# Low parts of the third pass's weight pieces made on GpSimd instead of VectorE

**Trace summary.** One profiled execution on the slowest core, in us unless ns is written; L12 is line 12 of the kernel. 1 busy time (PEld: TensorE's weight loads), 2 busy tenths in 40 slices (PEclk: granted clock), 3 DMA queues, 4 the chain that ended last, 5 costly groups with the idle time before them and its releaser, 6 DMA issues. The chain is left out here.

```text
span 968.7 us, 14634 instructions
## 1 busy us (share of the span) xinstructions
PE 959.1 (99%) x5497; PEld 853.3 (88%) x5497; DVE 527.4 (54%) x1548; ACT 286.8 (30%) x682; POOL 53.9 (6%) x86
## 2 busy tenths in 40 slices
PE   9999999999999999999999899999999999999998
PEld 6777798999999999999898789999999999999997
DVE  5888788766769523546838928737214422222221
ACT  6888641111124212122323322222113311111111
POOL 0010000000000000103103104011000000000000
PEclk9999999999999999999999999999999999999999
DMA  9970032102306520431716705513235503311300
GB/s 258 274 188 13 2 109 82 66 17 82 126 7 201 175 80 19 147 98 49 239 35 200 239 1 162 149 49 128 84 110 164 161 2 98 98 53 46 98 33 33
DMA packets 83928, 101.16 MB, mean 104 GB/s; under 512 B 27761, under 2 KB 50769, under 8 KB 83858
## 3 DMA queue, kind: packets, MB, share of 16 engines
q1 hardware_dynamic: 77682, 85.74, 29.5%
q0 software_dynamic: 3200, 9.45, 3.2%
q10 hardware_dynamic: 2976, 5.03, 1.5%
HBM read 67.17 MB, written 33.03 MB: 103 GB/s over the span
## 5 line engine op out<-in xcount | busy, mean ns | idle before, releaser
L803 DVE SCALAR_TENSOR_TENSOR hl<-pair_bank,hh 128x384 fp32r<-128x384 f32 x192 | 106.5, 555 | 369.6 <-ACT hh L554 369.1
L554 ACT ACTIVATE hh<-pair_bank 128x384 fp32r<-128x384 f32 x192 | 94.2, 491 | 589.0 <-PE pair_bank L1233 589.0
L1231 PE MATMUL pair_bank<-uh,w1h 128*128 128x384 f32 x768 | 260.6, 339 | 1.7 <-DVE ul L798 1.7
L1233 PE MATMUL pair_bank<-uh,w1l 128*128 128x384 f32 x768 | 259.2, 338 | 0.0
L1232 PE MATMUL pair_bank<-ul,w1h 128*128 128x384 f32 x768 | 258.2, 336 | 0.0
L1253 PE MATMUL bank<-w2h,hh 128*128 128x512 f32 x576 | 225.6, 392 | 2.2 <-DVE hl L803 2.1
L1255 PE MATMUL bank<-w2h,hl 128*128 128x512 f32 x576 | 227.7, 395 | 0.0
L1254 PE MATMUL bank<-w2l,hh 128*128 128x512 f32 x576 | 227.2, 394 | 0.0
L1231 PEld LDWEIGHTS pair_bank<-uh,w1h 128*128 128x128 f32 x768 | 144.6, 188 | 11.1 <-DVE ul L798 2.6
L1232 PEld LDWEIGHTS pair_bank<-ul,w1h 128*128 128x128 f32 x768 | 144.4, 188 | 7.2
L1233 PEld LDWEIGHTS pair_bank<-uh,w1l 128*128 128x128 f32 x768 | 144.1, 188 | 0.0
(11 more groups left out here) (112 smaller groups left out, 717.8 us busy)
## 6 DMA issues: line engine op xcount, KB each, us to landing
wraw<-w SPq DMA_DIRECT2D x64, 256.0 KB, 3.7
half<-res SPq DMA_DIRECT2D x36, 256.0 KB, 2.2
res<-half SPq DMA_DIRECT2D x12, 768.0 KB, 5.9
u_in<-un_t SPq DMA_DIRECT2D x48, 192.0 KB, 4.0
u_t<-acts SPq DMA_DIRECT2D x4, 1152.0 KB, 5.3
u_in<-u_t SPq DMA_DIRECT2D x6, 768.0 KB, 5.8
mixed<-res SPq DMA_DIRECT2D x18, 256.0 KB, 2.3
x<-mixed POOLq DMA_DIRECT2D x24, 192.0 KB, 5.1
```

Of the source, the lines that this page charges most:

```text
L554: nc.scalar.activation(hh[:, s % 2, :], hid_bank[s % 2][:, 0:GT], ACT.Relu).then_inc(s_hh, 1)
L803: nc.vector.scalar_tensor_tensor(hl[:, s % 2, :], hid_bank[s % 2][:, 0:GT], 0.0, hh[:, s % 2, :].bitcast(f32), ALU.max, ALU.subtract).then ...
L1231: mm(dst, w1h[:, f, c, :], uh[i][:, c, :], start=(c == 0), stop=False)
L1233: ins = mm(dst, w1l[:, f, c, :], uh[i][:, c, :], start=False, stop=(c == CT - 1))
```

**Starting point.**

- median of 3 runs: 970.51 us (969.66 to 973.11)
- profiled execution, its own time: 970.57 us
- span of the profiled execution: 968.7 us
- TensorE (PE) matmul busy: 959.1 us, 99%
- VectorE (DVE) busy: 527.4 us, 54%
- ScalarE (ACT) busy: 286.8 us, 30%
- GpSimd (POOL) busy: 53.9 us, 6%
- granted TensorE clock: 1.0 of full speed

**Reference program.**

```python
x = attention(q, k, v)                              # (4, 576, 512)
u = x + ((x.T @ U) @ V).T                           # first block
x = u + np.maximum(u @ w1_0, 0) @ w2_0
u = x + np.real(np.fft.fft(np.fft.fft(x, axis=1), axis=2))   # second block
un = (u - mean(u)) / np.sqrt(var(u) + 1e-6)
out = u + np.maximum(un @ w1_1, 0) @ w2_1
```

**Modification.** The third pass's 16 low parts are made by GpSimd: pieces 0 to 7 between its additions for the second batch (index 1), pieces 8 to 15 behind the issue of the third batch's loads. VectorE makes only those of the second and fourth pass, beside its part of the first.

```diff
+THIRD_AT = ((0, 1), (2, 3), (4, 5, 6, 7))
...
+            def third_weight_low(i):
+
+                n, (w, f) = 2 * PP + i, PIECES[i]
+                high, low = ((w1h[:, f, :, :].rearrange("p c n -> p (c n)"),
+                              w1l[:, f, :, :].rearrange("p c n -> p (c n)")) if w == 0
+                             else (w2h[:, f, :], w2l[:, f, :]))
+                pool.wait_ge(s_whigh, n + 1)
+                nc.gpsimd.tensor_tensor(low, wraw[:, n % RING, :], high.bitcast(f32),
+                                        ALU.subtract).then_inc(s_wsplit, 1)
+
...
             for b in range(BATCH):
                 load_x2(b)
+                if b == 2:
+                    for i in range(8, PP):
+                        third_weight_low(i)
                 for t in range(GROUPS):
                     second_tokens(b, t)
                     keep_u2(b, t)
+                    for i in THIRD_AT[t] if b == 1 else ():
+                        third_weight_low(i)
...
-                    for i in pieces_at(j) if q < PASSES else ():
+                    for i in pieces_at(j) if q in (1, 3) else ():
                         weight_low(PP * q + i)
```

**After the run.** Run time went up by 0.72%.

The change made the kernel slower: 977.7 us (977.29 to 978.07) against 970.41 us, ratio 1.0072, 95% interval 1.0059 to 1.0085. That is 7.3 us, outside the predicted range of 968.8 to 974.5 us.

The account below looks back on a forecast made before the run. TensorE was taken as never far from busy, so only its waits around the second-to-third pass boundary could move the time. Sum: 970.5 + 1.0 = 971.5 us, range 968.8 to 974.5.

Parts of the forecast that it names:

- Slower VectorE operations beside GpSimd's may add some tenths: VectorE operations running beside GpSimd's subtractions: they may become slower, adding some tenths of a us.
- Where the time would be lost through the raw buffers: Second-to-third pass boundary: GpSimd frees piece 13's buffer late, activation chunk ready at 544 to 545 us, TensorE waits 1.2 to 2.4 longer.
- the sum: Whole kernel: 970.5 us before plus 1.0 us for the change gives 971.5 us.
- The earlier pieces would land about in time: Raw weight pieces ahead of the late ones: their loads land about in time, no size given.
- VectorE's lag would take over the delay: Behind 557 us: VectorE's lag absorbs the delay, less 1.2 us saved on pieces 14 and 15; 0 to 1.3 us remain.
- The relief of VectorE: 16 subtractions of about 0.6 us leave VectorE; first TensorE wait and VectorE's later lag each shrink by about 1.2 us.
- The way named for a slower outcome: Each group of four pieces: ScalarE waits for loads in three or four steps, 1.5 us each; 976 us, slower chance 0.11.

**Why the prediction was wrong.**

**The main cause.** The change costs 7.3 us (977.7 against 970.4 us), mostly because GpSimd's subtractions read SBUF: as long as one runs, and often to the end of a row of them, VectorE's operations with two inputs in SBUF and its tensor_scalar stand still. With GpSimd's operations cut to 8 of 512 columns and all else of the change kept, the kernel took 972.3 us, so their length is worth 5.4 us by the medians, 6.6 us by the ratios, 3.8 us between the profiled executions. With VectorE's work unchanged and 16 idle subtractions on GpSimd, it took 984.4 us; with memsets in their place 972.8 us. The Trainium skill's page "SBUF — State Buffer", section "Who interferes with whom", says that a VectorE instruction with two SBUF inputs contends with a GpSimd instruction that reads SBUF and not with one that only writes, and that tensor_scalar can contend as well. The runs agree: 6.57 us for a subtraction of 0.67 us beside idle subtractions, 0.67 us beside memsets, and 3.68 us for a tensor_scalar of 0.17 us beside memsets.

**"Slower VectorE operations beside GpSimd's may add some tenths": the step that failed.** No row stood behind this size. In the first half of the exchange of the weight pieces (pieces 0 to 7) three operations took 1.80, 3.50 and 2.96 us instead of 0.42, 0.42 and 0.17 us; with the first eight pieces alone on GpSimd the kernel took 973.2 us, 2.8 us over the kernel before. In the second half the low part of an activation chunk took 5.06 us instead of 0.55. The clue was in the trace of before, where the second VectorE addition here took 0.86 us beside a GpSimd addition, against 0.41 us in the trace after, where none ran beside it:

```profile
515.30 0.42 DVE L939 TENSOR_TENSOR x<-x,dif 96x257 f32<-96x257 f32 x1
515.65 0.86 DVE L940 TENSOR_TENSOR x<-x,tot 96x255 f32<-96x255 f32 x1
```

```profile
515.35 0.87 POOL L444 TENSOR_TENSOR x<-x,tot 96x257 f32<-96x257 f32 x1 [0.66 <-DVE tot L936]
```

The change adds 20 us of such GpSimd operations to the 5.5 us that were there for the second batch.

**Where the time would be lost through the raw buffers: right in its path, low in its size.** The prediction had GpSimd stand behind its x2 loads, free the buffer of piece 13 late, and the activation chunk behind it be ready at 544 to 545 us. It was ready at 546.77 us, in a trace that was by then 1.95 us behind that of before, so at 544.8 us on the clock of the kernel before; the load that ScalarE waited for was that of piece 12, for 4.86 us, and piece 13 had landed by the time it was through. The prediction made 1.2 to 2.4 us of this for TensorE; its own times, with the 0.5 us of the low part, give 1.7 to 2.7 us (544.5 to 545.5 against 542.8), and behind 557 us 0.5 to 1.5 us instead of 0 to 1.3. TensorE's first matmul on that chunk came at 547.52 us, 2.7 us later than before on the same clock. With GpSimd's operations shortened this path was left nearly alone, and the kernel was 1.9 us slower than before by the medians and 0.4 us by the ratio (interval -1.2 to +1.9 us); the sum had +1.0.

**The earlier pieces would land about in time: right.** ScalarE waited 0.24 and 0.72 us for two of them.

**VectorE's lag would take over the delay behind the first step of the third pass (step 96), less 1.2 us for two pieces: wrong.** The delay against the kernel before grew by 1.6 us between steps 96 and 98. The folds (the additions and subtractions ahead of the Fourier mixing) on VectorE's path there took 6.57 us in three pairs of operations instead of 3.32 (2.36, 1.84 and 2.37 against 1.28, 0.76 and 1.28 us), held by GpSimd's pieces 13 to 15. And TensorE, after waits of 1.09 and 2.80 us, was granted 0.50 of its clock, 1.2 GHz, in 548 to 551 us: nine matmuls started over 3.59 us, from 547.52 to 551.11 us, where the same nine took 2.01 us in the kernel before (542.84 to 544.85, behind a wait of 1.42 us, at full clock). So 1.6 us went there, part of it in time that VectorE's lag would have cost anyway. The prediction had taken every wait of TensorE at its own length.

**The relief of VectorE**, 16 operations of 0.6 us taken off it, did show where nothing held it: with GpSimd's operations shortened, the first half of the exchange ended 0.8 us earlier than in the kernel before. In the change itself it was outweighed, and VectorE's busy time rose by 4.9 us with the 16 gone. The way named for a slower outcome, ScalarE waiting for loads in three or four steps, gave 976 us, close to the time, but by another mechanism, so that its nearness is luck: ScalarE waited long for one load only.

**What stays open.** Between steps 95 and 96 the delay grew by 3.2 us: 2.7 us by the late chunk and 0.5 us by the clock behind it (three matmuls in 1.10 us instead of 0.63). In that trace the load of piece 12 ended last; VectorE had come out of its 5.06 us hold and was idle for 0.68 us when the chunk was ready. VectorE was through with what stood behind the hold at 546.1 us, so by an estimate from the same rows the hold alone would have delayed TensorE there by some 2 us as well; the two overlap and their shares are not isolated. With pieces 8 to 11 made ahead of the x2 loads, ScalarE's long wait was gone and so was the long hold (0.96 us), and the kernel still took 977.0 us, but VectorE then waited 2.76 us for x2, so that run does not divide them. In the profiled execution with short GpSimd operations, the longest of its ten, the second half of the exchange cost 4.0 us through the late load and the clock behind it, against 4.8 us in the change, so in this pair the holds cost 3.7 us in the first half and 0.8 us in the second. Why VectorE is held through some rows of GpSimd operations and gets in between the operations of others is open too.

**What to carry to other kernels.**

Before work is moved to an idle GpSimd, list what VectorE does on its critical path at that moment: here two-input operations in SBUF waited out GpSimd's reads, tensor_scalar its reads and its writes, and a row of GpSimd operations without a gap could act as one long one, whatever the size of the waiting operation. Judge the move by where VectorE must be prompt and not by VectorE's busy share; operations with an input in PSUM and transposes ran at their usual length beside GpSimd (0.51 and 0.70 us). Waits of TensorE can cost more than themselves: look at the granted clock behind them.

**What the runs showed of the hardware that was not expected.**

- A VectorE operation can be held for a whole row of GpSimd operations: 5.06 us for four subtractions of 1.3 us, 6.57 us for six of 1.1 us. With a gap of 0.08 us between GpSimd's operations the first of these took 1.34 us. But in the run with pieces 8 to 11 ahead of the x2 loads the same operation took 0.82 and 0.96 us within a row of four that shows no gap, and the GpSimd operation behind each took 1.6 instead of 1.3 us. The Trainium skill's page "SBUF — State Buffer", section "SBUF: two separate sides", says that whichever side starts first gets the shared pair of ports for the whole instruction. The short holds agree with that; the 5.06 and 6.57 us are longer than any one GpSimd instruction, and there the measurement decides.
- Memsets of GpSimd hold a tensor_scalar of 96x6 on VectorE (3.68 us), but not its two-input subtractions (0.67 us).
- Behind waits of 1.09 and 2.80 us, with TensorE busy for 1.63 and 0.48 us of two stretches of 3 us, the granted clock was 0.50 for the next 3 us. In the run with gaps a single wait of 1.81 us was followed by a granted clock of 0.51 for 3 us; behind the wait of 1.42 us in the kernel before it stayed at 1.0.
